# A reordered front of the last layer, and second weights laid out in rows of 4 KB per partition

**Profiler page.** One profiled execution on the slowest core, in us unless ns is written; L12 is line 12 of the kernel. 1 busy time (PEld: TensorE's weight loads), 2 busy tenths in 40 slices (PEclk: granted clock), 3 DMA queues, 4 the chain that ended last, 5 costly groups with the idle time before them and its releaser, 6 DMA issues.

```text
span 1108.3 us, 19306 instructions
## 1 busy us (share of the span) xinstructions
PE 1091.4 (98%) x7993; PEld 894.0 (81%) x7993; DVE 480.5 (43%) x931; ACT 312.1 (28%) x669; POOL 8.4 (1%) x20
## 2 busy tenths in 40 slices
PE   8999999999999999999999999999999999999998
PEld 8899873567688888888888888888888888888886
DVE  6788852155443443334333433443334334333332
ACT  5466541131132332322222321222122213221110
POOL 1000000010000000000000000000000000000000
PEclk9999999999999999999999999999999999999999
DMA  7676249938731010001001100010011001000111
GB/s 259 218 253 219 99 145 357 389 140 255 212 86 48 10 48 20 1 20 46 12 1 26 41 10 3 29 48 1 1 38 39 1 1 38 20 1 29 48 48 48
DMA packets 39958, 91.67 MB, mean 83 GB/s; under 512 B 5184, under 2 KB 5440, under 8 KB 39872
## 3 DMA queue, kind: packets, MB, share of 16 engines
q1 hardware_dynamic: 39872, 90.42, 24.5%
HBM read 82.02 MB, written 4.72 MB: 78 GB/s over the span
## 4 chain that ended last, share of the span: by engine, by line
PE 96%; DMA 2%; DVE 1%; ACT 0%; issue 0%; SPq 0%; POOL 0%; POOLq 0%
PE ps L1068 24%; PE ps L1067 24%; PE ps L1066 24%; PE pj L1052 6%; PE ps L833 4%; PE pj L779 4%; PE ps L810 4%; PE ps L948 1%; PE ps L1014 1%; DMA wslot<-in_moe_w_dram 1%; PE ps L970 1%; PE ps L794 1%; PE pj L886 1%; PE pj L764 1%; DMA w1late<-in_moe_w_dram 1%; PE ps L764 1%
## 5 line engine op out<-in xcount | busy, mean ns | idle before, releaser
L1068 PE MATMUL ps<-w2hl,hsp 128*128 128x512 f32 x1152 | 452.6, 393 | 0.0
L1067 PE MATMUL ps<-w2hl,hsp 128*128 128x512 f32 x1152 | 451.3, 392 | 0.0
L1066 PE MATMUL ps<-w2hl,hsp 128*128 128x512 f32 x1152 | 449.3, 390 | 0.0
L700 DVE SCALAR_TENSOR_TENSOR hsp<-pj,hsp 128x384 fp32r<-128x384 f32 x382 | 191.1, 552 | 525.4 <-ACT hsp L466 525.3
L466 ACT ACTIVATE hsp<-pj 128x384 fp32r<-128x384 f32 x382 | 162.1, 491 | 651.8 <-PE pj L1052 651.8
L1068 PEld LDWEIGHTS ps<-w2hl,hsp 128*128 128x128 f32 x1152 | 216.6, 188 | 46.0
L1067 PEld LDWEIGHTS ps<-w2hl,hsp 128*128 128x128 f32 x1152 | 216.6, 188 | 42.4
L1066 PEld LDWEIGHTS ps<-w2hl,hsp 128*128 128x128 f32 x1152 | 216.7, 188 | 41.9
L708 DVE SCALAR_TENSOR_TENSOR acc<-ps,p_cur,acc 128x512 f32<-128x512 f32 x126 | 93.6, 743 | 12.8 <-PE ps L1068 12.8
L1052 PE MATMUL pj<-ct,a_cur 128*128 128x384 f32 x288 | 68.2, 338 | 0.0
L1052 PEld LDWEIGHTS pj<-ct,a_cur 128*128 128x128 f32 x288 | 53.2, 187 | 9.4
(11 more groups left out here) (150 smaller groups left out, 500.3 us busy)
## 6 DMA issues: line engine op xcount, KB each, us to landing
wslot<-in_moe_w_dram SPq DMA_DIRECT2D x68, 512.0 KB, 7.0
w1late<-in_moe_w_dram SPq DMA_DIRECT2D x56, 256.0 KB, 5.3
w2raw<-in_moe_w_dram SPq DMA_DIRECT2D x56, 256.0 KB, 2.6
vb<-in_v_dram SPq DMA_DIRECT2D x8, 650.0 KB, 4.1
qT<-in_q_dram SPq DMA_DIRECT2D x8, 576.0 KB, 3.9
out_dram<-acc SPq DMA_DIRECT2D x16, 256.0 KB, 2.0
kT<-in_k_dram SPq DMA_DIRECT2D x7, 576.0 KB, 6.2
a_all<-ast SPq DMA_DIRECT2D x28, 128.0 KB, 2.4
```

What stands on the lines that cost most here:

```text
L700: V.scalar_tensor_tensor(out=hsp[par][:, 1, ft, :], in0=hidden_bank(n, ft)[:, :CH], scalar=0.0, in1=hsp[par][:, 0, ft, :].bitcast(FP32), o ...
L1066: M(ps[4 + tt][:, :], hi, w[:, 0, ft, :], start=(ft == 0), stop=False)
L1067: M(ps[4 + tt][:, :], hi, w[:, 1, ft, :], start=False, stop=False)
L1068: ins = M(ps[4 + tt][:, :], lo, w[:, 0, ft, :], start=False, stop=(ft == FT - 1))
```

**Old kernel.**

| what | value |
|---|---|
| median of 3 runs | 1108.42 us (1107.81 to 1108.43) |
| the profiled execution's own time | 1110.24 us |
| span of its trace | 1108.3 us |
| granted TensorE clock, mean | 0.998 |
| TensorE matmul busy | 1091.4 us, 98% of the span |
| VectorE, ScalarE, GpSimd busy | 480.5 us, 312.1 us, 8.4 us |
| chain of waits, share of the span | TensorE 96%, DMA 2%, VectorE 1% |
| matmuls of `second` (L1066, L1067, L1068) on the chain | 24% each |

**Computes.**

```python
x = attention(q, k, v, w_phi)                 # 4 x 8 x 576 x 64, reshaped to (2304, 512)

# soft mixture: 32 slots, 4 for each of 8 experts
logits = x @ phi
d = softmax over tokens;  c = softmax over slots
slot_out[e] = maximum(slot_input[e] @ w1[e], 0) @ w2[e]     # slot_input = d.T @ x
x = c @ slot_out

# second mixture (the "long layer")
logits = x @ w_gate;  P = exp(logits - logits.max())
for _ in range(8):
    P /= P.sum(1) + 1e-09;  P /= P.sum(0) + 1e-09;  P *= N / E
for e in range(8):
    out += P[:, e:e+1] * (maximum(x @ w1[e], 0) @ w2[e])    # w1: 512 x 1024, w2: 1024 x 512
```

**Modification.** The change has two parts. The host lays both w2 tensors out so that the two rows of a 512 KB chunk that belong to one partition are neighbours (4 KB in a row, where there were two pieces of 2 KB); the transfers' addresses follow. The front of the long layer is put in another order: the four `a_tile` calls run back to back, the gate's product is split around the spread of A, its logits, maximum and exponential move into steps 0, 1 and 2 of the long layer, and the balancing rounds start at step 3 (`SINK_AT`) in place of step 0; the first step begins after five (`HELD`) of the eight `first` matmuls and takes the other three between its own; GpSimd splits the odd tiles of w2 of expert 0, with a count of its own, VectorE the even ones. One half of `so` is transposed ahead of the last chunk's products, and the `keep_warm` calls are changed.

```diff
@@ load addresses
-                eng.dma_start(wslot[s][:, :].rearrange("p (i d) -> p i d", i=2), w2_c[4 * hf + g, r]).then_inc(slot_loaded[s], 16)
+                eng.dma_start(wslot[s][:, :], moe_w2[4 * hf + g, r]).then_inc(slot_loaded[s], 16)
-                sp.dma_start(w2first[:, 2 * i:2 * i + 2, :], w2c_c[0, i]).then_inc(w2first_loaded[i], 16)
+                sp.dma_start(w2first[:, 2 * i:2 * i + 2, :].rearrange("p i d -> p (i d)"), moe2_w2[0, i]).then_inc(w2first_loaded[i], 16)
-                    sp.dma_start(w2raw[:, w % 2, :], w2b_c[e, w]).then_inc(w2_loaded[w % 2], 16)
+                    sp.dma_start(w2raw[:, w % 2, :], moe2_w2[e, w // 2][:, D * (w % 2):D * (w % 2) + D]).then_inc(w2_loaded[w % 2], 16)
@@ GpSimd
-            for w in range(POOL_FROM, FT):
+            for w in range(1, FT, 2):
                 pool.wait_ge(w2_hi, w + 1)
-                pool.wait_ge(w2_split, w)
-                G.tensor_tensor(w2hl[0][:, 1, w, :], w2first[:, w, :], w2hl[0][:, 0, w, :].bitcast(FP32), ALU.subtract).then_inc(w2_split, 1)
+                G.tensor_tensor(w2hl[0][:, 1, w, :], w2first[:, w, :], w2hl[0][:, 0, w, :].bitcast(FP32), ALU.subtract).then_inc(w2_pool, 1)
@@ ScalarE
-            w2_first(0)
-
             act.wait_ge(chunk_used, BEFORE_LATE)
             A(aq[:, :], ps[4][:, :F // 4], ACT.Copy).then_inc(aq_stored, 1)
-            w2_first(1)
+            w2_first(0)
...
+            w2_first(1)
             for ft in range(FT):
                 hidden(0, 0, [ft])
                 if 0 < ft < FT - 1:
                     w2_first(ft + 1)
-            act.wait_ge(gmax_stored, 1)
-            A(p_tok[:, :, :].rearrange("p t e -> p (t e)"), ps[3][:, :NT * E], ACT.Exp, bias=sm[:, 5:6]).then_inc(p_exp, 1)
...
+                        if first and j < NC and step == SINK_AT - 1:
+                            act.wait_ge(gmax_stored, 1)
+                            A(p_tok[:, :, :].rearrange("p t e -> p (t e)"), ps[3][:, :NT * E], ACT.Exp, bias=sm[:, 5:6]).then_inc(p_exp, 1)
@@ VectorE: gate_copied() is the four copies to gbd, now after hidden(0, 0, ...);
@@ gate_maximum(0), (1), (2) are the old reduce_max, reduce_max + negate, copy to sm[:, 5:6]
                         if opening:
-                            if 0 < step <= SINK:
-                                columns_even(step - 1)
-                            if step < SINK:
+                            gate_maximum(step)
+                            if 0 < step - SINK_AT <= SINK:
+                                columns_even(step - SINK_AT - 1)
+                            if step == SINK_AT:
+                                dve.wait_ge(p_exp, 1)
+                            if 0 <= step - SINK_AT < SINK:
                                 rows_even()
             for ft in range(FT):
                 hidden(0, 0, [ft])
-                if 0 < ft < POOL_FROM - 1:
+                if ft % 2 == 1 and ft < FT - 1:
                     w2_rest(0, ft + 1, w2first[:, ft + 1, :], ft + 2)
@@ TensorE
+            def so_transposed(hf):
+
+                pe.wait_ge((so_act, so_dve)[hf], 1)
+                for kt in range(KT):
+                    ins = TR(ps[6 + hf][:, P * kt:P * kt + P], so[hf][:, P * kt:P * kt + P], ident[:, :])
+                ins.then_inc(st_ready, 1)
...
                         keep_warm((0, 8, 26, 34)[fc], ps[2])
+                        if fc == 3:
+                            pe.wait_ge(ct_act, 4)
+                            so_transposed(0)
...
-            for hf in range(2):
-                (the same transposes, of both halves)
-            keep_warm(4, ps[2])
+            keep_warm(6, ps[2])
+            so_transposed(1)
+            keep_warm(2, ps[2])
...
+            def gate_maximum(step):
+                if step == 0:
+                    gate_logits()
+                elif step == 1:
+                    pe.wait_ge(gmax_found, 1)
+                    TR(ps[3][0:1, 256:256 + P], sm[:, 4:5], ident[:, :]).then_inc(gmax_row, 1)
+                elif step == 2:
+                    pe.wait_ge(gmax_negated, 1)
+                    M(ps[3][:, 400:401], ones[0:1, :], sm[0:1, 7:8], start=True, stop=True).then_inc(gmax_spread, 1)
+
             for kt in range(KT):
+                a_tile(kt)
+            gate([0, 1])
             pe.wait_ge(aq_stored, 1)
             (the four matmuls into ps[4 + g])
+            gate([2, 3]).then_inc(gate_ready, 1)
...
                 for ft in range(FT):
+                    if opening and HELD <= ft + HELD < FT:
+                        first(0, 0, [ft + HELD], a_all[:, 0, :], bank_used=False)
                     if tt == 0:
                         pe.wait_ge(h_lo, FT * n + ft + 1)
-                        if c == 0:
-                            pe.wait_ge(w2_split, FT * e + ft + 1)
+                        if opening:
+                            pe.wait_ge((w2_split, w2_pool)[ft % 2], ft // 2 + 1)
+                        elif c == 0:
+                            pe.wait_ge(w2_split, FT * e + ft + 1 - FT // 2)
...
                         if opening:
-                            if 0 < step <= SINK:
-
-                                pe.wait_ge(col_part, step)
+                            gate_maximum(step)
+                            if 0 < step - SINK_AT <= SINK:
+
+                                pe.wait_ge(col_part, step - SINK_AT)
                                 M(ps[3][:, :E], ones[:, :], sm[:, 8:8 + E], start=True, stop=True).then_inc(col_sum, 1)
...
-            for g in range(4):
-                pe.wait_ge(a_lo, g + 1)
-                first(0, 0, range(FT // 4 * g, FT // 4 * (g + 1)), a_all[:, 0, :], bank_used=False)
+            for ft in range(HELD):
+                if ft % 2 == 0:
+                    pe.wait_ge(a_lo, ft // 2 + 1)
+                first(0, 0, [ft], a_all[:, 0, :], bank_used=False)
+            pe.wait_ge(a_lo, 4)
+            keep_warm(4, ps[7])
@@ host
+    for name in ("moe_w2", "moe2_w2"):
+        laid[name] = laid[name].reshape(E, FT // 2, 2, P, D).transpose(0, 1, 3, 2, 4).reshape(E, FT // 2, P, 2 * D)
```

More of the change, by code:

```diff
@@ L44 @@
 FIRST_BANKS = [0, 1, 2, 5, 6, 0, 1, 2]
-POOL_FROM = 4
 HB = 3
 SINK = 8
+SINK_AT = 3
+GATE_COL = 480
+HELD = 5
 SLOT = F * 4
@@ L141, in build @@
     w1_c = moe_w1.rearrange("e (kt p) f -> e kt p f", p=P)
-    w2_c = moe_w2.rearrange("e (c i p) d -> e c p i d", p=P, i=2)
     w1b_c = moe2_w1.rearrange("e (kt p) f -> e kt p f", p=P)
-    w2c_c = moe2_w2.rearrange("e (c i p) d -> e c p i d", p=P, i=2)
-    w2b_c = moe2_w2.rearrange("e (c p) d -> e c p d", p=P)
     ctx = ExitStack()
@@ L196, in build @@
         w2_loaded = [sem("w2_loaded0"), sem("w2_loaded1")]
-        w2_hi, w2_split = sem("w2_hi"), sem("w2_split")
+        w2_hi, w2_split, w2_pool = sem("w2_hi"), sem("w2_split"), sem("w2_pool")
         acur_stored = sem("acur_stored")
@@ L306, in _ @@
                 sp.wait_ge(chunk_used, before + 1)
-                sp.dma_start(w2first[:, 2 * i:2 * i + 2, :], w2c_c[0, i]).then_inc(w2first_loaded[i], 16)
+                sp.dma_start(w2first[:, 2 * i:2 * i + 2, :].rearrange("p i d -> p (i d)"), moe2_w2[0, i]).then_inc(w2first_loaded[i], 16)
             def load_w2(e, tiles):
                 for w in tiles:
-                    sp.wait_ge(w2_split, FT * e + w - 1)
-                    sp.dma_start(w2raw[:, w % 2, :], w2b_c[e, w]).then_inc(w2_loaded[w % 2], 16)
+                    sp.wait_ge(w2_split, FT * e + w - 1 - FT // 2)
+                    sp.dma_start(w2raw[:, w % 2, :], moe2_w2[e, w // 2][:, D * (w % 2):D * (w % 2) + D]).then_inc(w2_loaded[w % 2], 16)
             sp.wait_ge(chunk_used, 2 * CHUNKS)
@@ L322, in _ @@
                     for w in range(2):
-                        sp.dma_start(w2raw[:, w, :], w2b_c[1, w]).then_inc(w2_loaded[w], 16)
+                        sp.dma_start(w2raw[:, w, :], moe2_w2[1, w // 2][:, D * (w % 2):D * (w % 2) + D]).then_inc(w2_loaded[w], 16)
                 if p >= 2:
@@ L647, in _ @@
             V.tensor_copy(ct[:, 2048:N], ps[1][:, P:P + N - 2048]).then_inc(ct_dve, 1)
-            dve.wait_ge(chunk_used, 2 * CHUNKS)
-            V.tensor_copy(so[1][:, :], ps[5][:, :]).then_inc(so_dve, 1)
             link(V.memset(gbd[:, :, :], 0.0))
@@ L652, in _ @@
             V.tensor_copy(st_view(0), st_psum(0)).then_inc(st_dve, 1)
[L654 to L657, removed]
+            dve.wait_ge(chunk_used, 2 * CHUNKS)
+            V.tensor_copy(so[1][:, :], ps[5][:, :]).then_inc(so_dve, 1)
             def w2_rest(par, w, raw, count):
@@ L683, in columns_even, with gate_copied @@
                 dve.wait_ge(p_even, it + 1)
[L686 to L692, removed]
+            def gate_copied():
+                dve.wait_ge(gate_ready, 1)
+                for r in range(4):
+                    ins = V.tensor_copy(gbd[NS * r:NS * r + NS, r, :], ps[3][NS * r:NS * r + NS, GATE_COL:GATE_COL + E])
+                ins.then_inc(gate_stored, 1)
+            def gate_maximum(step):
+                if step == 0:
```

(47 more changed lines are left out.)

**After the run.** About level: a run takes 0.38% less time than it did.

The changed kernel takes 1106.03 us (median of 14 runs, 1103.84 to 1108.69), the kernel before, in the same number of runs, 1110.19 us (1107.81 to 1113.36). The ratio is 0.9962, with an interval of 0.9953 to 0.9971: 4.2 us less. The span of the profiled execution went from 1108.3 to 1104.1 us.

The account below looks back on a forecast made before the run. The long layer was taken as TensorE-bound from its first step, with gain only in its front. Minus 4.6 plus 1.9, plus 0.6, minus 0.6 gave about 2.7 us less: 1105.7 us, between 1103.6 and 1107.8.

Parts of the forecast that it names:

- First step, from the A tiles to its end: Long layer's front: with the gate off the path and ScalarE setting the pace, the step ends 4 to 5 us earlier.
- The clock: Start of the long layer: it had fallen to 0.76 from 225 us; a like fall was expected after the shorter gap.
- The weights' rows: Middle layer: weight transfers held TensorE for about 1 us; longer rows may return half of it.
- Given back: TensorE work that remains: logits 1.37 us and maximum about 0.5 us between busy steps, transposes 0.66 us ahead of the last products.
- transposes ahead of the last products: Ahead of the last products, the transposes were to add 0.66 us.
- Logits and maximum: Moved between later busy steps: 1.37 us for the logits and about 0.5 us for the maximum's two operations remain TensorE work.
- steps 10 and 11: Long layer: a balancing round and a w2 tile on VectorE together take about 5 us of a 6 us step, which fits.
- The way in which it could have ended on the other side: First step stalls on ScalarE's and GpSimd's splits, clock low some 6 us more, costing 3 us: 1109.0 us.

**Why the prediction came out as it did.**

The forecast was 1105.7 us, 2.7 us less than a first median of 1108.4 us. Measured were 1106.03 us against 1110.19 us, 4.2 us less. The direction and the place were right: all of the gain lies in the front, from the middle layer's first product to the end of the long layer's first step, which went from 62.36 to 57.76 us; the rest of the kernel is unchanged within 0.3 us. The gain was underestimated by 1.5 us, and one of its two largest causes was not named. That the time itself was missed by only 0.3 us is luck: the first median was 1.8 us lower than that of more executions, and this made up for the gain that was missing.

**The main cause.** The order of the front brings 3.4 of the 4.6 us by which the front shrank. Two terms carry it. With the old sharing of the w2 tiles of the first expert put back, so that GpSimd splits tiles 4 to 7 in one chain behind VectorE's tile 3, the changed kernel's front is 2.3 us longer and the timed kernel 2.4 us slower (ratio to before 0.9984 in place of 0.9962). Put into the kernel before, without and with fillers, the new sharing shortens the front by 1.5 to 1.6 us behind the last products. With the gate's logits and maximum put back between the A tiles the changed kernel's front is 2.0 us longer, of which a short fall of the clock accounts for 0.3 us at most. The terms overlap, so they don't add up to 3.4. The other part of the change, rows of 4 KB, brings 1.2 us whether it is added to the old order or taken from the new one.

**First step, from the A tiles to its end.** The forecast said 4 to 5 us earlier, with 4.6 in the sum; from the start of the A tiles the trace shows 4.83 us (18.29 to 13.46). The pace that it gave, 0.89 us of ScalarE for a hidden tile and a w2 tile, is what the trace shows. Four A tiles in one row take 1.98 us, where 2.3 were assumed from single ones. But the forecast put all of this down to the gate and the order of the matmuls. GpSimd had no part in it, whose 5.58 us in one row had ended at 232.91 us, 0.4 us ahead of the last tile's matmuls, and whose chain ends the step 2.3 us later when it is put back. The number came out right since the new end was worked out from ScalarE's pace, which holds only with the new sharing: there GpSimd's last 1.29 us end at 227.49 us, and the last tile's matmuls start at 227.64.

**The clock.** The forecast expected it to fall again; in the changed kernel's trace it stayed at full level, and over a whole execution its mean was 1.000 in 10 of 14 executions (14 of 72 for the kernel before). That step failed, and it was worth less than it looks. Fillers (transposes whose result nobody reads) that kept the clock of the kernel before at full level left its front at 62.37 us against 62.36, since TensorE then waited for GpSimd. The fillers of the changed kernel don't matter in its trace either (57.75 us without them, 57.76 with them). What decides on the fall is open: of two kernels in which TensorE does the same ahead of the first step, one fell to 0.76 in the stretch from 225 us, and the other, with only the sharing between VectorE and GpSimd changed, didn't.

**The weights' rows.** Half of TensorE's wait for weights in the middle layer, 0.5 to 0.6 us, was forecast; the whole wait of 1.1 us went, and the front is 1.2 us shorter with the layout alone. The transfers ran at 411 in place of 387 GB/s, so that the chunks were there before the fillers ended. This term was 0.6 to 0.7 us too small. The Trainium skill, "DMA: Bandwidth & Descriptors", section "Why small descriptors are slow (HBM only)", names a fixed cost of about 3 cycles for each packet; an estimate from its figures (64 and 128 beats for 2 and 4 KB) gives 2% more rate, and the 6% measured here are more than that.

**Given back.** The transposes ahead of the last products were put at 0.66 us. They take 0.44 us there, and the part behind those products is 0.12 us shorter (1.86 to 1.74), so that 0.3 us is the price. Logits and maximum were put at 1.9 us, and that holds: the logits cost 1.13 us, and all that follows the first step is 0.24 us longer than before although a wait in it for late weights (those from which the rest of A is made) went from 0.9 to 0.4 us, which leaves about 0.7 us for the rest of the gate's work. That shorter wait, 0.5 us, was no term of the forecast. That steps 10 and 11 have room for a balancing round and a w2 tile on VectorE holds: TensorE has no wait for VectorE from the second step on.

The way in which it could have ended on the other side, a first step stalled by ScalarE and GpSimd with the clock low for 6 us more, did not come about: TensorE waited for new tiles for about 0.8 us in that step, at full clock.

The misses all point one way: 0.6 us for the rows, 0.3 for the transposes, 0.5 for the late weights and 0.25 for the step make the 1.65 us between the 2.7 us that were forecast and the 4.36 us by which the traces differ. The last two are near what one trace can resolve: the part behind the front varies by 0.3 us, once by 0.6, between kernels that are the same there.

**What to carry to other kernels.**

Before a slow stretch is put down to what is busy in it, look at what ends just before its last piece on the other engines: two limits that end within half a microsecond of each other hide each other, and lifting one alone brings nothing (62.36 to 62.37 us here). When a slower engine helps out, give it every second piece as the pieces come, and not the last ones in a row: four tiles of 1.29 us each held the step for 2.3 us as a chain behind VectorE, while alternated only the time of one stands behind ScalarE's last tile. Small dependent operations that nothing needs yet belong between later busy steps, where they cost their own time only (about 1.9 us here) and not their waits.

**What the runs showed of the hardware.**

- GpSimd needs 1.29 us for the subtraction of a tile of 128x512 in fp32, VectorE 0.68 us. The Trainium skill, "GPSIMD Engine Reference", section "3.1 Elementwise — side-by-side cycle accounting", gives a ratio of 1.96 at 2048 elements; this case has 1.9.
- VectorE's subtraction took 0.99 us at 223.46 us, beside GpSimd's of 222.61 us, where it takes 0.67 to 0.69 us while GpSimd is idle (kernel before); alternating the tiles makes them meet. The Trainium skill, "GPSIMD Engine Reference", section "1. Specifications", says that the two engines share their SBUF interfaces, with contention where VectorE has two SBUF inputs. The trace agrees: here, at 225.31 us (0.94 us), and twice in the kernel before with the new sharing (0.98 and 0.96 us), VectorE's subtraction began while GpSimd's ran and ended 0.54 to 0.55 us after GpSimd's had ended. GpSimd's own stayed at 1.28 to 1.30 us. The 0.3 us weren't isolated by a run.
- With weights in rows of 4 KB in place of 2 KB the transfers ran at 411 in place of 387 GB/s (stretch from 200 to 205 us); from 160 to 240 us the same bytes went in 8360 in place of 12968 packets.
- Whether the clock fell after the same work on TensorE differed between traces: mean granted clock 0.76 from 225 to 230 us in the kernel before and 1.00 with only the sharing of the w2 tiles changed.
